# The logarithm of a decay's magnitude as ln re + ln(1 + (im/re)^2)/2, with its sums split into two calls and the first twenty turns reordered

**Profile.** One profiled execution on the slowest core, in us unless ns is written; L12 is line 12 of the kernel. 1 busy time (PEld: TensorE's weight loads), 2 busy tenths in 40 slices (PEclk: granted clock), 3 DMA queues, 4 the chain that ended last, 5 costly groups with the idle time before them and its releaser, 6 DMA issues.

```text
span 978.8 us, 15363 instructions
## 1 busy us (share of the span) xinstructions
PE 923.5 (94%) x6014; PEld 881.4 (90%) x6014; DVE 559.8 (57%) x960; ACT 373.0 (38%) x536; POOL 183.2 (19%) x207
## 2 busy tenths in 40 slices
PE   2799999999879999999999999999999999999996
PEld 0677978888769999999999999999999999999995
DVE  7998787755565666666644545444454544445442
ACT  7997998846443444444431111111111111111111
POOL 7246353533752111100000010100101010010101
PEclk9999999999979999999999999999999999999999
DMA  5554432120378977666601010100001010000000
GB/s 194 144 164 163 93 90 81 19 59 17 115 238 298 313 243 253 223 197 194 187 29 33 8 41 1 49 1 25 25 10 40 1 49 1 25 25 1 25 1 24
DMA packets 68661, 90.56 MB, mean 93 GB/s; under 512 B 26575, under 2 KB 55519, under 8 KB 68580
## 3 DMA queue, kind: packets, MB, share of 16 engines
q1 hardware_dynamic: 57444, 62.91, 21.4%
q0 software_dynamic: 4288, 14.18, 4.1%
q10 hardware_dynamic: 6848, 12.39, 3.7%
HBM read 69.72 MB, written 19.72 MB: 91 GB/s over the span
## 4 chain that ended last, share of the span: by engine, by line
PE 85%; ACT 6%; issue 3%; DVE 2%; POOL 2%; DMA 2%; SPq 0%; POOLq 0%; ACTq 0%; DVEq 0%
PE psum L2076 30%; PE psum L2088 15%; PE psum L2027 10%; PE psum L2040 10%; PE psum L1777 4%; PE psum L1786 4%; PE psum L1822 2%; PE psum L1767 2%; PE psum L1803 2%; PE psum L1825 2%; PE psum L1756 1%; PE psum L1758 1%; ACT L1375 1%; ACT arena L1453 1%; PE psum L1997 1%
## 5 line engine op out<-in xcount | busy, mean ns | idle before, releaser
L2076 PE MATMUL psum<-xT_parts,w_parts 128*128 128x384 f32 x1728 | 318.5, 337 | 1.8 <-issue 1.8
L2076 PEld LDWEIGHTS psum<-xT_parts,w_parts 128*128 128x128 f32 x1728 | 303.9, 188 | 2.1 <-issue 2.1
L1357 DVE TENSOR_TENSOR group_work<-group_work,psum 128x384 f32<-128x384 f32 x96 | 53.3, 555 | 235.0 <-ACT group_work L1734 235.0
L1734 ACT ACTIVATE group_work<-psum 128x384 f32<-128x384 f32 x96 | 47.1, 491 | 364.3 <-PE psum L2076 359.7
L2088 PE MATMUL psum<-w_parts,act_parts 128*128 128x384 f32 x864 | 168.0, 338 | 1.3 <-DVE act_parts L1364 1.2
L2088 PEld LDWEIGHTS psum<-w_parts,act_parts 128*128 128x128 f32 x864 | 152.4, 188 | 4.0 <-DVE act_parts L1364 4.0
L635 POOL DMA_INDIRECT out<-group_work,sorted_id x24 | 23.4, 976 | 535.6 <-ACT group_work L1741 530.7
L2027 PE MATMUL psum<-xT_parts,expert_parts 128*128 128x400 f32 x576 | 117.2, 348 | 1.9 <-DVE expert_parts L1299 1.6
L2040 PE MATMUL psum<-act_parts,expert_parts 128*128 128x400 f32 x576 | 114.8, 343 | 0.0
L2027 PEld LDWEIGHTS psum<-xT_parts,expert_parts 128*128 128x128 f32 x576 | 103.6, 188 | 2.4 <-DVE expert_parts L1299 1.7
L2040 PEld LDWEIGHTS psum<-act_parts,expert_parts 128*128 128x128 f32 x576 | 104.8, 188 | 0.2
(11 more groups left out here) (201 smaller groups left out, 1055.1 us busy)
## 6 DMA issues: line engine op xcount, KB each, us to landing
group_work<-in_w_pieces SPq DMA_DIRECT2D x64, 384.0 KB, 4.0
yT_scratch<-group_work ACTq DMA_DIRECT2D x8, 600.0 KB, 6.3
arena<-in_q_rows SPq DMA_DIRECT2D x24, 192.0 KB, 3.8
arena<-in_k_rows SPq DMA_DIRECT2D x24, 192.0 KB, 4.3
arena<-in_v_rows SPq DMA_DIRECT2D x24, 192.0 KB, 3.6
x_scratch<-x_all SPq DMA_DIRECT2D x24, 192.0 KB, 1.9
group_work<-yT_scratch SPq DMA_DIRECT2D x8, 576.0 KB, 3.8
xs_scratch<-group_work POOLq DMA_DIRECT2D x7, 576.0 KB, 5.4
```

The source lines that it names most:

```text
L1357: link(nc.vector.tensor_tensor(sig[:, w % 2, :], sig[:, w % 2, :], psum[:, w % 2, 0:GW], ALU.mult))
L2076: last = nc.tensor.matmul(psum[:, b, 0:GW], wt[:, i, k, f * P:(f + 1) * P], x_p[:, j, g % 2, k, 0:GW], start=(k == n == 0), stop=(k == KC ...
```

**Timings so far.**

| | before |
|---|---|
| median of 3 runs | 978.82 us (978.59 to 982.46) |
| profiled execution, own time | 980.54 us |
| its span in the trace | 978.8 us |
| busy: TensorE (PE), VectorE (DVE) | 923.5 us (94%), 559.8 us (57%) |
| busy: ScalarE (ACT), GpSimd (POOL) | 373.0 us (38%), 183.2 us (19%) |
| TensorE busy from 0 to 140, 140 to 220, 220 to 260 us | 111.32, 75.94, 38.84 us |

**Computes.**

```python
def _attn_ref(q, k, v, a_re, a_im):          # each (4, 8, 768, 48), f32
    mag = np.sqrt(a_re * a_re + a_im * a_im)
    scale = np.minimum(mag, 0.999) / (mag + 1e-06)
    a_re_n, a_im_n = (a_re * scale, a_im * scale)
    ...
    for t in range(S):
        ar, ai = (a_re_n[:, :, t, :, None], a_im_n[:, :, t, :, None])
        new_re = ar * S_re - ai * S_im
        new_im = ar * S_im + ai * S_re
        kv = np.einsum('bhd,bhe->bhde', k[:, :, t], v[:, :, t])
        S_re, S_im = (new_re + kv, new_im)
        y[:, :, t] = np.einsum('bhd,bhde->bhe', q[:, :, t], S_re)
# then: x = rows of y; logits = x @ w_gate + modality_bias[modality_id];
# each row goes through its best expert (relu(x @ w1[e]) @ w2[e], scaled by its softmax gate);
# then (silu(x @ w_gate) * (x @ w_val)) @ w_out
```

**Patch.** From chunk 1 on the logarithm of the magnitude is formed as ln re + ln(1 + (im/re)^2)/2 in place of half the logarithm of re^2 + im^2; chunk 0 keeps the squares. The largest |im| is no longer looked for by a pass of its own: a running maximum is taken in the pass that forms re^2 + im^2 (chunk 0) or (im/re)^2 (later chunks), and the vote compares these with bounds of their own. The sum of the logarithms and the sum of the angles become two calls with two semaphores, so that the exponential waits for the first alone. The first sums wait for the triangles and no longer for all constants. The calls of the first twenty turns stand in another order on every engine, and so do the first loads.

The loads of SyncE:

```diff
+            def load_router():
+                sp.wait_ge(s_pc, POOL_REC)
+                for half in range(2):
+                    sp.dma_start(mix[half * HALF:half * HALF + D, :, D2:MIX],
+                                 moe_w_gate.rearrange("(j f d) e -> f d j e", f=2, d=D)[half]).then_inc(c_mix, 16)
+
+            load_a(1, 0)
             load_a(0, 0, (0,))
+            load_a(1, 1)
             load_a(0, 1)
+            keep_turns(0, 0)
+            load_qk(0, 2)
             load_qk(0, 0)
-            load_a(1, 0)
-            load_a(1, 1)
+            load_v(0)
+            load_qk(0, 3)
             load_qk(0, 1)
-            load_qk(0, 2)
-            keep_turns(0, 0)
-            load_qk(0, 3)
-            load_v(0)
-            load_qk(1, 0)
+            load_qk(1, 2)
             load_a(2, 0)
+            load_qk(1, 1)
+            load_router()
             load_a(2, 1)
+            load_v(1)
             keep_turns(0, 1)
             spread_decay(0)
-            sp.wait_ge(s_pc, POOL_REC)
-            for half in range(2):
-                sp.dma_start(mix[half * HALF:half * HALF + D, :, D2:MIX],
-                             moe_w_gate.rearrange("(j f d) e -> f d j e", f=2, d=D)[half]).then_inc(c_mix, 16)
-            for b in range(1, B):
-                load_qk(1, b)
-            load_v(1)
+            load_qk(1, 0)
+            load_qk(1, 3)
```

VectorE, its new functions and the start of its order:

```diff
-            def highest_im(k):
-                m, bs = PIECES[k]
-                a_loaded(dve, k)
-                nc.vector.tensor_reduce(guard[:, 1, k:k + 1], aas[m % 2][:, 1, bs], AX.XY, ALU.max,
-                                        apply_absolute_value=True).then_inc(c_high, 1)
...
                 m, bs = PIECES[k]
                 dve.wait_ge(c_sq, k + 1)
                 dve.wait_ge(c_re2, k + 1)
-                nc.vector.tensor_tensor(la[:, m % 3, bs], la[:, m % 3, bs], im2_of(k), ALU.add).then_inc(c_m2, 1)
+                nc.vector.tensor_tensor_reduce(la[:, m % 3, bs], la[:, m % 3, bs], im2_of(k), 1.0, 0.0, ALU.add, ALU.max,
+                                               guard[:, 1, k:k + 1]).then_inc(c_m2, 1)
 
             def ratio(k):
                 m, bs = PIECES[k]
                 dve.wait_ge(c_rcp, k + 1)
                 nc.vector.tensor_tensor(lb[:, m % 3, bs], aas[m % 2][:, 1, bs], lb[:, m % 3, bs], ALU.mult).then_inc(c_ratio, 1)
+
+            def square_ratio(k):
+                m, bs = PIECES[k]
+                dve.wait_ge(c_ratio, k + 1)
+                dve.wait_ge(c_low, k + 1)
+                nc.vector.tensor_tensor_reduce(lc_of(k), lb[:, m % 3, bs], lb[:, m % 3, bs], 1.0, 0.0, ALU.mult, ALU.max,
+                                               guard[:, 1, k:k + 1]).then_inc(c_r2, 1)
+
+            def ln_mag(k):
+                m, bs = PIECES[k]
+                dve.wait_ge(c_ln, k + 1)
+                nc.vector.scalar_tensor_tensor(la[:, m % 3, bs], lc_of(k), 0.5, la[:, m % 3, bs], ALU.mult, ALU.add
+                                               ).then_inc(c_lm, 1)
+
+            def capped_ln_a(k):
+                m, bs = PIECES[k]
+                dve.wait_ge(c_corr, k + 1)
+                nc.vector.scalar_tensor_tensor(la[:, m % 3, bs], la[:, m % 3, bs], LN_CAP, lc_of(k), ALU.min, ALU.subtract
+                                               ).then_inc(c_L, 1)
...
+            lowest_re(0)
+            square_re(0)
+            square_re(1)
+            ratio(0)
             nc.vector.memset(psum[:, 6, :], 0.0).then_inc(c_y0, 1)
-            square_re(0)
             mag2(0)
-            lowest_re(0)
-            highest_im(0)
-            ratio(0)
-            ln_a(0)
-            highest_im(1)
-            square_re(1)
             lowest_re(1)
             mag2(1)
             fraction(0)
+            lowest_re(2)
+            ln_a(0)
+            fraction(1)
             ratio(1)
-            fraction(1)
-            lowest_re(2)
+            ratio(2)
+            square_ratio(2)
             ln_a(1)
-            ratio(2)
             rotate(0)
-            square_re(2)
...
-                if prepared and at == 2:
-                    highest_im(prepared)
                 if prepared and at == 6:
-                    ln_a(prepared)
+                    capped_ln_a(prepared)
                 if u <= UNITS:
                     mask(u - 1)
                 if u % 2 == 0 and 0 <= done < NT:
                     sum_logits(done)
                 if prepared and at == 0:
                     lowest_re(prepared)
-                if prepared and at == 2:
-                    mag2(prepared)
-                if prepared and at == 4:
+                if prepared and at == 1:
                     ratio(prepared)
+                    square_ratio(prepared)
+                if prepared and at == 3:
+                    ln_mag(prepared)
                 if prepared and at == 7:
                     add_carry(m + 2)
                 if u in CUMULATE:
```

ScalarE, its functions, the start of its order, and the loop by turn:

```diff
             def ln_re(k):
                 m, bs = PIECES[k]
                 a_loaded(act_e, k)
                 slot_free(act_e, k)
-                nc.scalar.activation(lb[:, m % 3, bs], aas[m % 2][:, 0, bs], ACT.Ln).then_inc(c_lnre, 1)
-
-            def square_re(k):
-                m, bs = PIECES[k]
-                nc.scalar.activation(la[:, m % 3, bs], aas[m % 2][:, 0, bs], ACT.Square).then_inc(c_re2, 1)
+                ln_to = lb if k < 2 else la
+                nc.scalar.activation(ln_to[:, m % 3, bs], aas[m % 2][:, 0, bs], ACT.Ln).then_inc(c_lnre, 1)
 
             def square_im(k):
                 m, bs = PIECES[k]
                 a_loaded(act_e, k)
-                if k >= 2:
-                    act_e.wait_ge(c_low, k + 1)
-                    act_e.wait_ge(c_lnre, k + 1)
-                    act_e.wait_ge(c_re2, k + 1)
                 nc.scalar.activation(im2_of(k), aas[m % 2][:, 1, bs], ACT.Square).then_inc(c_sq, 1)
 
             def inverse_re(k):
                 m, bs = PIECES[k]
                 act_e.wait_ge(c_lnre, k + 1)
-                nc.scalar.activation(lb[:, m % 3, bs], lb[:, m % 3, bs], ACT.Exp, scale=-1.0).then_inc(c_rcp, 1)
+                ln_at = lb if k < 2 else la
+                nc.scalar.activation(lb[:, m % 3, bs], ln_at[:, m % 3, bs], ACT.Exp, scale=-1.0).then_inc(c_rcp, 1)
 
             def ln_mag2(k):
                 m, bs = PIECES[k]
                 act_e.wait_ge(c_m2, k + 1)
                 nc.scalar.activation(la[:, m % 3, bs], la[:, m % 3, bs], ACT.Ln).then_inc(c_ln, 1)
 
+            def ln_ratio(k):
+                act_e.wait_ge(c_r2, k - 1)
+                nc.scalar.activation(lc_of(k), lc_of(k), ACT.Ln, bias=1.0).then_inc(c_ln, 1)
+
             def inverse_mag(k):
                 m, bs = PIECES[k]
-                act_e.wait_ge(c_low, k + 1)
-                act_e.wait_ge(c_ln, k + 1)
-                nc.scalar.activation(lc_of(k), la[:, m % 3, bs], ACT.Exp, scale=-0.5).then_inc(c_inv, 1)
+                if k < 2:
+                    act_e.wait_ge(c_low, k + 1)
+                    act_e.wait_ge(c_lnre, k + 1)
+                    act_e.wait_ge(c_ln, k + 1)
+                else:
+                    act_e.wait_ge(c_lm, k - 1)
+                nc.scalar.activation(lc_of(k), la[:, m % 3, bs], ACT.Exp, scale=-0.5 if k < 2 else -1.0).then_inc(c_inv, 1)
 
             def correction(k):
                 m, bs = PIECES[k]
...
 
             def angle(k):
                 m, bs = PIECES[k]
-                act_e.wait_ge(c_ratio, k + 1)
+                if k < 2:
+                    act_e.wait_ge(c_ratio, k + 1)
+                else:
+                    act_e.wait_ge(c_r2, k - 1)
                 nc.scalar.activation(lb[:, m % 3, bs], lb[:, m % 3, bs], ACT.Arctan).then_inc(c_th, 1)
 
             def decays(n):
                 m, b = divmod(n, B)
-                act_e.wait_ge(c_lt, n + 1)
+                act_e.wait_ge(c_Lt, n + 1)
                 after(act_e, c_qk, n - 1)
...
             ln_exp_tables()
+            ln_re(0)
             square_im(0)
-            ln_re(0)
+            inverse_re(0)
+            trig_tables()
+            angle(0)
+            square_im(1)
+            ln_exp_tables()
             ln_mag2(0)
-            inverse_re(0)
+            ln_mag2(1)
             inverse_mag(0)
             correction(0)
+            ln_re(1)
+            ln_re(2)
+            inverse_mag(1)
+            decays(0)
+            correction(1)
+            inverse_re(1)
+            inverse_re(2)
+            decays(1)
             trig_tables()
-            angle(0)
-            ln_exp_tables()
-            ln_re(1)
-            square_im(1)
-            decays(0)
-            inverse_re(1)
-            ln_mag2(1)
-            inverse_mag(1)
-            correction(1)
-            decays(1)
-            ln_re(2)
-            inverse_re(2)
-            trig_tables()
-            act_e.wait_ge(s_pc, POOL_REC)
             trig(0, 0)
             angle(1)
             angle(2)
             ln_exp_tables()
```

(272 more changed lines are left out.)

69 lines of the change are left out of this document (40 added, 29 removed).

**Predicted.** It took ScalarE's order to bound how soon TensorE fills, and TensorE's pace to bound the stage later. Gains of about 2.4 us before 68 us and 1 us behind gave 978.8 - 3.4, near 975.5 us; 8 in 10 between 969 and 981.5.

**After the run.** New time over old: 1.0107, so slower.

| | before | changed |
|---|---|---|
| median | 979.18 us | 990.74 us (988.32 to 991.43) |
| ratio to before, 95% interval | | 1.0107 (1.0078 to 1.0135) |
| profiled execution, own time / span | 980.54 / 978.8 us | 991.25 / 989.5 us |
| ScalarE busy | 373.0 us | 360.6 us |

A forecast was written before the change was run, and what follows sets the result against it.

The forecast's parts named there:

- ScalarE's order sets how soon TensorE is full: Linear-attention stage, first quarter of the span: ScalarE's order decides when TensorE fills; later TensorE's pace rules, about 1.2 us lost in 20.
- the nine passes of 1.48 us: ScalarE passes removed: squares of im (chunk 1) and of both parts (chunks 2 to 5); three before 68 us, six behind.
- 2.4 us gained on the way to a full TensorE: Up to near 68 us: 5.9 us off ScalarE, against about 2 us later start and 1.5 us for chunk 2's angle.
- square and sum as a swap for the passes that went: On VectorE, square_ratio with ln_mag replaces mag2 and the capping; no separate time was given.
- Four loads ahead of re of chunk 0 delay the start by about 2 us: Kernel start: chunk 1's loads go first, three issues take 1.35 us, first pass (before at 5.18) about 2 us later.
- Behind 68 us the saved passes fill slack, about 1 us: After the second trigonometric group: six passes saved for chunks 3 to 5 fill mostly slack, gaining about 1 us.
- The other side: Strongest contrary case: new order stalls TensorE on two late sums, delayed start costs twice as much, 984 us; slower 0.12.

**Why the prediction was wrong.**

**The main cause.** The changed kernel took 990.74 us against 979.18, though ScalarE worked 12.4 us less. The larger part of the loss comes with the new formula: it makes one serial chain over two engines out of two chains that ran side by side. Before, the squares of re and im led to the logarithm, its inverse and the correction, while ln re, 1/re, the ratio and the angle went their own way. Now the second logarithm, and all that follows it, stands behind ln re, 1/re, the ratio and its square, and work passes from ScalarE to VectorE and back once more for each chunk. The engines run in one fixed order, so such hand-overs stand in front of evacuations (ScalarE's copies of the transposed q and k) and masks that TensorE waits for. The new arithmetic in the old order of loads and turns took 991.78 us against 978.73. With its dependence on the ratio removed (im squared in place of im/re, all passes kept, the ratio back in its old place) it took 982.63 against 977.96. So about 8.4 of 13 us come with that dependence, in that order of the turns. They are not waits alone: with the full chain TensorE's granted clock dipped oftener, behind waits of TensorE. Summed as (1 - granted clock) x 5 us over stretches of 5 us of the attention, 6.8 us of full clock are missing in that trace and 1.7 in that of the short chain, so by this estimate up to 5 of the 8.4 us can be the clock.

**The two other parts.** The loads of chunk 1 that go ahead of chunk 0 cost 5.5 us: with them put back the changed kernel took 985.25 us in place of 990.74. What is left then is 6.5 us above the kernel before (978.73), half of the 13 us, so the new order of the turns is a gain. That these 6.5 us are the chain's is inferred from the old order; in the new order no run took the dependence away alone. The clock is no rival for the loss itself: from 20 to 260 us the trace of the kernel before misses 5.2 us of full clock by the same sum and that of the changed kernel 3.4.

**Point by point.**
- *ScalarE's order sets how soon TensorE is full, so fewer ScalarE passes help.* This step failed. ScalarE's busy time fell by 12.4 us, near the nine passes of 1.48 us that were counted, but much of it became waiting: within the first 150 us ScalarE waited 7.3 us for VectorE where it had waited 0.8 (2.4 of them for the late first ratio, 4.9 for the new passes), and in the chain of waits that ends last VectorE rose from 2 to 7% while ScalarE fell from 6 to 3%. Where the forecast had 2.4 us gained on the way to a full TensorE, the changed kernel was 5.3 us behind at turn 8 (which began at 77.32 us before), and 1.0 us behind with the loads put back. The forecast counted passes by engine and treated square and sum as a swap for the passes that went; it did not ask which pass now stands behind which.
- *Four loads ahead of re of chunk 0 delay the start by about 2 us.* Mis-sized. The forecast counted the time of the issues, and the load of re was indeed issued 1.86 us later (2.68 against 0.82 us). But the first pass slipped by 3.66 us and the first ratio by 5.05 (13.91 against 8.86), because VectorE squares the second half of chunk 0, whose data came at 12.98 us, before that ratio. In the end the loads cost 5.5 us. With the same loads in the old order the first ratio slipped by 2.5 us and the kernel lost 2.9, so the size came from loads and order together.
- *Behind 68 us the saved passes fill slack, about 1 us.* Wrong in sign. The lag (the start of a turn's evacuation, less that in the kernel before) grew from 5.3 us at turn 8 to 9.1 us at turn 27. Part of it is the late angle of chunk 3, with the add of the carry behind it and two masks behind that (TensorE idle for 2.16 us). With the add of the carry moved behind the masks the last lag is 1.06 us smaller in the trace; the times (984.16 us against 985.25, each with a kernel before of its own) do not separate it from noise.
- *The other side was given as a stall on the late sums and a start twice as dear, 984 us.* The start did cost twice as much and more; the long chain was not among the reasons.

**What stays open.** Moving the new passes behind the evacuations and masks made the kernel slower (988.69 us): in this program's order the chain must end before ScalarE changes to the table of the sines, and the sine and cosine then came late (VectorE waited 5.4 us for them). Whether some other order hides the chain was not tried. Nor was it taken apart what the split of the sums and the running maxima cost by themselves; together with the remaining hand-over they are within the 4.7 us that the short chain is still above the kernel before (3.6 to 8.0 by the interval).

**What to carry to other kernels.**

Before counting passes saved on the busiest engine, write down for each new pass what it waits for: a formula with fewer passes can be slower if it puts two parallel chains in series across engines with fixed orders. Look at the time at which the first result of the first chunk exists; a load that goes ahead of it can cost its whole delay (5.7 us at the first ratio and 5.5 us at the end of the kernel here). To find where a delay is made, compare the start of one recurring instruction turn by turn; a constant difference shows that nothing behind that turn adds to it. Look at the granted clock in both traces before the difference is put down to waits.

**What the runs showed of the hardware.**

**Two engines that read at once.** VectorE's square with the running maximum takes 1.75 us for 128x1536 alone, and 2.47 us while GpSimd works on q and k. The timelines of the changed kernel, VectorE and GpSimd:

```profile
29.63 2.47 DVE L891 CUSTOM_DVE_ANT_0 x_all<-arena 128x1536 f32<-128x1536 f32 x1
32.02 0.08 DVE L891 DVE_READ_ACCUMULATOR2_ANT guard<- 128x1 f32 x1
```

```profile
30.45 2.50 POOL L487 TENSOR_TENSOR arena<-arena 128x384 f32<-128x384 f32 x1
```

GpSimd's product took 1.01 us at other times (112.55 us in the same trace). The buffer that is written is not the reason: in the old order the square into the same buffer took 1.75 us at 28.80 us, with GpSimd idle. The running maximum itself is cheap, an extra instruction of 0.08 us: the plain product of the ratio, of the same size, takes 1.75 us too. The Trainium skill, SBUF — State Buffer, "SBUF: two separate sides", says that a VectorE instruction with two inputs in SBUF and a GpSimd instruction that reads SBUF share one pair of ports as an exclusive lock, so that one of them waits. The trace agrees in that both grew, by 0.7 and 1.5 us.

**A table change costs 1.28 us and no more here.** The sines' table load stands between two passes of ScalarE without a gap:

```profile
28.06 0.50 ACT L1455 ACTIVATE arena<-psum 128x384 f32<-128x384 f32 x1
28.58 1.28 ACT L1397 ACT_TABLE_LOAD   x1
29.87 0.84 ACT L1470 ACTIVATE arena<-arena 128x768 f32<-128x768 f32 x1
```

The Trainium skill, ScalarE: Activation LUTs, "What ACT_TABLE_LOAD costs", adds a drain to the load, for about 2.66 us in all. In this trace that drain does not show, and the measurement decides.

**The clock dips at other places in other traces.** The kernel before in its profiled execution had TensorE's granted clock at 0.52 and 0.79 from 70 to 80 us, with TensorE busy 5.00 and 3.89 of each 5 us. The lower of its two levels, 1.2 of 2.4 GHz, is 0.5; the means between mix both. Before the fall TensorE had waited 0.61 us at 67 and 1.34 us at 69 us:

```profile
70.00:75.00 5.00, 5.00 (x33) 4.91 (x34) 4.34 (x6) 4.21 (x5) 2.21 (x2) 0.52 0.57 81
75.00:80.00 5.00, 3.89 (x28) 3.21 (x25) 3.80 (x4) 2.65 (x3) 4.91 (x3) 0.79 0.00 0
```

The same kernel with the loads alone changed had a dip between 20 and 40 us, which began while TensorE waited 7.83 us (until 29.90) and went on while it was busy, and the full clock at 70:

```profile
20.00:30.00 10.00, 2.17 (x5) 0.76 (x3) 8.74 (x10) 9.68 (x12) 4.55 (x4) 0.79 0.44 133
30.00:40.00 10.00, 9.69 (x46) 7.59 (x47) 9.96 (x9) 8.63 (x10) 4.32 (x4) 0.70 0.51 182
70.00:75.00 5.00, 3.67 (x40) 3.46 (x38) 4.31 (x7) 4.96 (x7) 0.00 (x0) 1.00 0.24 4
```

Between the evacuations of turns 7 and 8 its lag fell from +2.34 to -0.83 us. These 3.2 us are near the clock that the kernel before misses from 70 to 80 us, (0.48 + 0.21) x 5 = 3.5 us, so the dip is the likely reason (the kernel before has another, 0.79 and 0.86 from 40 to 50 us; the changed kernel has two, 0.91 and 0.75 from 65 to 75 and 0.87 and 0.79 from 120 to 130 us); what the dip between 20 and 40 us cost is not shown. A single trace of two such kernels can so hide a difference that the medians of ten and thirteen executions show (2.9 us here).
